# A routed expert stage whose 128x128 transposes leave TensorE: h by transfers and VectorE, x by quarter gathers

**Trace summary.** How to read it: one execution, slowest core, us unless ns; L and a number is a source line. 1 busy time by engine, 2 the same in 40 slices (tenths; PEclk the granted TensorE clock), 3 DMA queues, 4 the chain that set the end, 5 groups by cost and what they waited for, 6 DMA issues and landing times.

```text
span 1009.3 us, 17631 instructions
## 1 busy us (share of the span) xinstructions
PE 984.3 (98%) x5968; PEld 852.7 (84%) x5969; DVE 495.3 (49%) x1003; ACT 435.1 (43%) x756; POOL 136.5 (14%) x171
## 2 busy tenths in 40 slices
PE   6999999999999999999999999999999999999995
PEld 5888888888888888898888988888888888888884
DVE  3653455455455456456366597554223424345553
ACT  2764444444543544534544546333223323335442
POOL 3012101001001001001000002021111211211210
PEclk9999999999999999999999999999999999999998
DMA  8523211112112012012021014146111212452830
GB/s 330 188 104 127 73 32 54 52 35 73 39 40 79 28 47 84 23 52 83 4 71 44 32 43 146 53 175 243 43 42 47 111 42 68 182 200 65 339 125 21
DMA packets 28774, 91.83 MB, mean 91 GB/s; under 512 B 4062, under 2 KB 4190, under 8 KB 23584
## 3 DMA queue, kind: packets, MB, share of 16 engines
q1 hardware_dynamic: 23904, 76.48, 21.4%
q0 software_dynamic: 4800, 14.42, 4.4%
HBM read 78.30 MB, written 13.89 MB: 91 GB/s over the span
## 4 chain that ended last, share of the span: by engine, by line
PE 90%; DVE 4%; ACT 2%; issue 2%; DMA 1%; DVEq 0%; POOL 0%; SPq 0%; ACTq 0%; POOLq 0%
PE ps L1357 25%; PE ps L1340 25%; PE ps L1446 16%; PE ps L1471 13%; PE ps L1253 3%; PE ps L1456 3%; PE ps L1261 2%; PE ps L1430 1%; PE ps L1278 1%; ACT W L692 1%; PE ps L1270 1%; DVE arena L859 1%; DMA arena<-x_rows,arena 1%; DMA arena<-table 1%; DVE W L1074 0%
## 5 line engine op out<-in xcount | busy, mean ns | idle before, releaser
L1357 PE MATMUL ps<-W,GS 128*128 128x512 f32 x1152 | 280.0, 396 | 1.8 <-DVE GS L848 1.8
L1340 PE MATMUL ps<-XS,W 128*128 128x384 f32 x1536 | 278.9, 336 | 2.1 <-DVE XS L811 1.6
L1340 PEld LDWEIGHTS ps<-XS,W 128*128 128x128 f32 x1536 | 269.4, 188 | 8.0 <-DVE XS L811 1.8
L1357 PEld LDWEIGHTS ps<-W,GS 128*128 128x128 f32 x1152 | 212.3, 188 | 51.0 <-issue 3.1
L1446 PE MATMUL ps<-W,XS 128*128 (+1 forms) x696 | 172.4, 397 | 2.4 <-DVE XS L1078 2.4
L844 DVE SCALAR_TENSOR_TENSOR arena<-ps,arena 128x384 f32<-128x384 f32 x128 | 71.1, 556 | 204.3 <-ACT arena L642 204.2
L1471 PE MATMUL ps<-W,XS 128*128 (+1 forms) x696 | 165.7, 393 | 1.2 <-DVE XS L1084 1.2
L638 ACT ACTIVATE arena<-ps 128x384 f32<-128x384 f32 x128 | 62.8, 490 | 221.7 <-PE ps L1340 189.0
L1446 PEld LDWEIGHTS ps<-W,XS 128*128 128x128 f32 x696 | 129.3, 190 | 29.7 <-issue 4.5
L1471 PEld LDWEIGHTS ps<-W,XS 128*128 128x128 f32 x696 | 128.5, 188 | 27.0 <-issue 1.4
L859 DVE CUSTOM_DVE_ANT_0 arena<-arena 128x512 bf16<-128x512 f32 x168 | 118.3, 743 | 0.0
(11 more groups left out here) (167 smaller groups left out, 591.9 us busy)
## 6 DMA issues: line engine op xcount, KB each, us to landing
arena<-w SPq DMA_DIRECT2D x32, 1024.0 KB, 6.3
arena<-kT SPq DMA_DIRECT2D x24, 256.0 KB, 2.9
arena<-qT SPq DMA_DIRECT2D x24, 256.0 KB, 3.3
arena<-v SPq DMA_DIRECT2D x24, 256.0 KB, 4.3
arena<-k SPq DMA_DIRECT2D x24, 256.0 KB, 4.4
x_rows<-arena SPq DMA_DIRECT2D x24, 256.0 KB, 4.9
arena<-w_out SPq DMA_DIRECT2D x4, 1024.0 KB, 5.0
arena<-w_in SPq DMA_DIRECT2D x3, 1024.0 KB, 5.0
```

The costliest lines, as they stand in the source:

```text
L1340: last = pe.matmul(ps_h[g % 2], w_in_s[a][:, g // 4, k_, (g % 4) * P:(g % 4 + 1) * P], xs[half][b][:, k_, :], start=(k_ == 0 and a + b == ...
L1357: last = pe.matmul(ps_x[s], GS[:, g % 2, a, s * P:(s + 1) * P], w_out_s[b][:, g, :], start=(g == 0 and a + b == 0), stop=(g == GF - 1 and ...
```

**Timings so far.**

| What | us |
| --- | --- |
| median of 3 runs | 1010.57 (1010.51 to 1011.48) |
| profiled execution, its own time | 1011.04 |
| its span in the profile | 1009.3 |
| TensorE matmul busy | 984.3 (98%) |
| VectorE busy | 495.3 (49%) |
| ScalarE busy | 435.1 (43%) |
| GpSimd busy | 136.5 (14%) |

**Reference program.**

```python
# q, k, v: (4, 8, 768, 64); 3072 tokens of 512 after attention
def _moe_ref(x, w_in, w_out):                    # 512 -> 2048 -> 512, dense
    g = softplus(x @ w_in)
    return g @ w_out
def _moe2_ref(x, w_gate, w1, w2):                # 8 experts, 512 -> 1024 -> 512
    logits = x @ w_gate
    expert_idx = np.argmax(logits, axis=1)
    gate_w = softmax(logits)[arange(N), expert_idx]
    for e in range(E):
        mask = expert_idx == e
        h = np.maximum(x[mask] @ w1[e], 0.0)
        out[mask] = gate_w[mask, None] * (h @ w2[e])
reference = lambda: _moe2_ref(_moe_ref(_attn_ref(q, k, v), w_in, w_out), w_gate, w1, w2)
# _attn_ref: decayed linear attention, state = gamma*state + k v^T, y = scale * q state
```

**Modification.** TensorE transposes x only for the first four tiles, and h for none. After relu, SyncE issues four transfers per tile that lay h out by quarters of 32 rows in h_q (in the room of GS), and VectorE's 32x32 block transpose writes it into PSUM. From the fifth tile on, x is gathered as four indirect transfers of 128 rows of 128 columns, and one VectorE block transpose of 128x512 finishes it; the indices for that come from a small matmul and a few VectorE steps. The order of w1's and w2's rows is changed on the host to suit. ScalarE, not SyncE, issues the loads of experts 3 to 7, right after its split of the buffer that the load overwrites, and waits there for VectorE's low part. mm2 writes two PSUM banks in turn (the last tile a third), the last y has a buffer of its own, and the kernel asks for 8192 of dynamic DMA scratch. ScalarE and VectorE have a new order of work within a tile.

```diff
+        h_q = GSf[:, 0:FE]
+        y_last = sb("y_last", [P, D], F32)[:]
-        ps_tx, ps_y2 = ps[:, 0, :], ps[:, 5, :]
+        ps_tx = ps[:, 0, :]
+        ps_y2, ps_yl = [ps[:, 5, :], ps[:, 6, :]], ps[:, 7, :]
...
 # SyncE
+            def h_by_quarter(t):
+                sp.wait_ge(s_relu, 2 * t + 2)
+                if t:
+                    sp.wait_ge(s_th, 2 * t)
+                if t >= NT0:
+                    sp.wait_ge(s_hq, 16 * QT * t)
+                for b in range(QT):
+                    sp.dma_start(h_q[b * QL:(b + 1) * QL, :].rearrange("i (a f) -> i a f", a=QT),
+                                 h_sb[:, b * FE // QT:(b + 1) * FE // QT]).then_inc(s_hq, 16)
+
             load_weights(2, 1)
-            load_weights(3, 0)
-            for r in range(4, E):
-                load_weights(r, 0)
-                load_weights(r - 1, 1)
-            load_weights(E - 1, 1)
+            for t in range(TA + 1, NT):
+                h_by_quarter(t)
...
 # GpSimd
+            def gather(t, q):
+                pool.tensor_copy(src_cq[:, q, :], src_q[:, bass.ds(t - TA, 1), :].rearrange("p o b -> p (o b)")).then_inc(s_ic, 1)
+                pool.wait_ge(s_ic, t + 1)
+                pool.sem_inc(s_turn, 1)
+                for b in range(QT):
+                    pool.indirect_dma_start(out=x_in[q][:, b * P:(b + 1) * P], out_offset=None, in_=x_quarters,
+                                            in_offset=bass.IndirectOffsetOnAxis(ap=src_cq[:, q, b:b + 1].bitcast(U32), axis=0),
+                                            bounds_check=quarter_bound, oob_is_err=False).then_inc(s_gx[q], 16)
...
 # ScalarE
             def relu(t, n):
                 act.wait_ge(s_m1, 2 * t + n + 1)
                 if not (isinstance(t, int) and t == 0):
-                    act.wait_ge(s_th, 2 * t)
+                    act.wait_ge(s_hq, 16 * QT * t)
...
                     split_high(visit + 2, bass.ds(par, 1), which)
+                    load_next(visit + 2, which, act.value_load(expert_i[0:1, at1(visit + 3)], min_val=0, max_val=E - 1))
+
+            def load_next(r, which, e):
+
+                raw_w, loaded, split, src = ((raw1, s_r1, s_w1, w1), (raw2, s_r2, s_w2, w2))[which]
+                for p in range(2):
+                    cols = slice(p * HALF // 2, (p + 1) * HALF // 2)
+                    act.wait_ge(split, 2 * r + p + 1)
+                    act.dma_start(raw_w[:, cols], src[bass.ds(e, 1), :, cols].rearrange("o p n -> (o p) n")
+                                  ).then_inc(loaded[p], 16)
+
+            def tile(j, ahead=2):
+                before, after = steer(j - 1), steer(j + 1)
+                relu(j + 1, 0)
+                relu(j + 1, 1)
                 if ahead >= 2:
                     tile_x_high(j + 2)
-                if refills and ahead >= 1:
-                    refill(j + 1, 0, after)
+                refill(j - 1, 1, before)
+                h_high(j + 1)
+                refill(j + 1, 0, after)
...
 # VectorE
+            def tile_x_transposed(t, q, i):
+                dve.wait_ge(s_ulo, t)
+                dve.wait_ge(s_gx[q], landed(t, i))
+                dve.transpose(ps_tx.rearrange("p (t k l) -> p t k l", t=QT, k=KD),
+                              x_in[q].rearrange("p (t l k) -> p t k l", t=QT, k=KD)).then_inc(s_tx, 1)
+            def h_transposed(t):
+                dve.wait_ge(s_hq, 16 * QT * t + 16 * QT)
+                for n in range(2):
+                    if not (isinstance(t, int) and t == 0):
+                        dve.wait_ge(s_tlo, 2 * t + n - 1)
+                    squares = h_q.rearrange("p (a k l) -> p a k l", a=QT, l=QL)[:, :, 4 * n:4 * n + 4, :]
+                    dve.transpose(ps_th[n].rearrange("p (k i a) -> p a k i", a=QT, i=QL), squares).then_inc(s_th, 1)
...
+            def tile(j, q, sc, i, ahead=2):
+                before, after = steer(j - 1), steer(j + 1)
+                if ahead >= 2:
+                    tile_x_transposed(j + 2, q, i)
                 if ahead >= 2:
                     tile_x_low(j + 2)
-                if ahead >= 1:
-                    refill(j + 1, 0, after)
+                refill(j - 1, 1, before)
+                h_transposed(j + 1)
+                h_low(j + 1)
                 scale_y(j, q, sc)
-
+                refill(j + 1, 0, after)
...
 # TensorE
-            def tile(j, q, arrived, ahead=2):
+            def tile(j, q, ahead=1):
                 if ahead >= 1:
                     nvisit, npar = steer(j + 1)
                     mm1(j + 1, 0, nvisit, npar)
-                h_transpose(j, ahead == 0)
-                if ahead >= 1:
                     mm1(j + 1, 1, nvisit, npar)
-                if ahead >= 2:
-                    x_transpose(j + 2, q, arrived)
                 visit, par = steer(j)
-                mm2(j, visit, par)
+                mm2(j, visit, par, ps_y2[q] if ahead else ps_yl)
...
-    nc = bacc.Bacc("TRN2", target_bir_lowering=False, num_devices=1)
+    nc = bacc.Bacc("TRN2", target_bir_lowering=False, num_devices=1, dynamic_dma_scratch_size=8192)
```

More of the change, by code:

```diff
@@ L52 @@
 TJ = TA + TT
+QT = 4
+QL = P // QT
 PIECE = 4 * D
@@ L327, in x_of, with by_quarter, x_pieces, tx_pieces @@
             return a[:, :, cols].rearrange("p (b k) t -> p b k t", b=2)
+        def by_quarter(a):
+            return a.rearrange("p (t k l) -> p k t l", t=QT, k=KD)
+        def x_pieces(a, t):
+            return blk(a, KD) if isinstance(t, int) and t < TA else by_quarter(a)
+        def tx_pieces(a, t):
+            return blk(a, KD) if isinstance(t, int) and t < TA else a.rearrange("p (k t l) -> p k t l", k=KD, t=QT)
+        def landed(t, i):
+            return 16 * (t // 2 + 1) if isinstance(t, int) and t < TA else 16 * (TA // 2) + 16 * QT * i
         def chunk_of(c6):
@@ L539, in _ @@
             stored(EC // SUB)
-            gather(0, 0)
-            gather(1, 1)
+            gather_early(0, 0)
+            gather_early(1, 1)
             pool.wait_ge(s_idx, 1)
             pool.wait_ge(s_tx, 1)
-            gather(2, 0)
-            tile(0, 0)
+            gather_early(2, 0)
+            pool.wait_ge(s_tx, 2)
+            gather_early(3, 1)
+            scatter(0, 0)
             pool.wait_ge(s_tx, 3)
@@ L744, in refill @@
                     split_high(visit + 2, bass.ds(par, 1), which)
-            def tile(j, ahead=2, refills=True):
-                if refills and ahead >= 1:
[L748 to L751, removed]
-                if ahead >= 1:
-                    relu(j + 1, 0)
-                    relu(j + 1, 1)
+                    load_next(visit + 2, which, act.value_load(expert_i[0:1, at1(visit + 3)], min_val=0, max_val=E - 1))
[10 more added lines that the diff above has]
+                relu(j + 1, 1)
                 if ahead >= 2:
                     tile_x_high(j + 2)
-                if refills and ahead >= 1:
-                    refill(j + 1, 0, after)
+                refill(j - 1, 1, before)
+                h_high(j + 1)
+                refill(j + 1, 0, after)
             for j in range(1, TA):
-                tile(j, refills=False)
+                h_high(j)
+                relu(j + 1, 0)
+                relu(j + 1, 1)
+                tile_x_high(j + 2)
                 if j >= TA - 2:
@@ L778, in _ @@
             ending(NT0)
-            h_high(final)
+            act.sem_inc(s_relu, 2 * (NT - NT0))
+            for p in range(2):
+                act.wait_ge(s_r1[p], 16 * E)
+                act.wait_ge(s_r2[p], 16 * E)
         @block.vector
@@ L1167, in _ @@
             tile_x_low(1)
+            spread_lanes()
             dve.wait_ge(s_lg, 1)
@@ L1170, in _ @@
             choose(EC, NCH, late, late_wide)
+            h_transposed(0)
             h_low(0)
@@ L1173, in _ @@
             route_tiles()
-            tile_x_low(2)
             scale_y(0, 0, None)
+            late_slots()
+            h_transposed(1)
+            h_low(1)
             late_indices()
-            h_low(1)
             steering()
@@ L1181, in _ @@
             slot_gates()
+            h_transposed(2)
             h_low(2)
+            tile_x_transposed(4, 0, 1)
             tile_x_low(4)
@@ L1196, in refill @@
                     split_low(visit + 2, bass.ds(par, 1), which)
-            def tile(j, q, sc, ahead=2):
-                if ahead >= 1:
[L1200 to L1203, removed]
+            def tile(j, q, sc, i, ahead=2):
+                before, after = steer(j - 1), steer(j + 1)
+                if ahead >= 2:
+                    tile_x_transposed(j + 2, q, i)
                 if ahead >= 2:
                     tile_x_low(j + 2)
-                if ahead >= 1:
-                    refill(j + 1, 0, after)
+                refill(j - 1, 1, before)
+                h_transposed(j + 1)
+                h_low(j + 1)
                 scale_y(j, q, sc)
+                refill(j + 1, 0, after)
+            h_transposed(TA - 1)
             h_low(TA - 1)
```

(59 more changed lines are left out.)

93 lines of the change are left out of this document (66 added, 27 removed).

**Effect.** Change in run time: +6.0%.

The changed kernel takes 1071.6 us (median of 4 runs, 1068.5 to 1073.4) against 1010.5 us: 1.060 times the time of before, 95% interval 1.057 to 1.063. I had forecast 985 us. From the page of the profile after: span, busy time, parts of the 40 slices, and groups (L1580 is now mm1, L1595 mm2, L1182 and L1159 VectorE's transposes of h and x, L497 the transfers of h).

What follows compares the result with a forecast made beforehand. The prediction took TensorE to bound the expert stage: 1010.6 us less 36 us of transposes, plus 11 us (about 9 for changes of expert, 2 for the stage's start), gives 985 us, with a range of 972 to 1004 us.

Steps and rivals of the forecast that it cites:

- What it takes off TensorE: Expert stage: 0.87 us of h transposes from 29 tiles and 0.44 us of x transposes from 25, 36 us.
- The cost at a change of expert: Tiles where an expert's weights come in: stalls of 1 to 2 us at each of six changes, about 9 us.
- both have room: Expert stage, 45 us window: VectorE has 11.7 to 24.5 us of work and ScalarE 13.1 to 21.2.
- the way of h: From mm1's end to its mm2: relu, transfers, transpose, high and low half within 10.9 us, about 8 us for transfers.
- the stage's start: Start of the expert stage: the added steps of the routing cost 2 us.
- The x part: From the fifth tile: 25 x 0.44 us off TensorE; VectorE's transpose 0.7 us, four GpSimd gathers at 1.05 us each.
- The way to the other side: Most tiles: h transfers queue behind weights, each of 29 waits 1.6 us, 1020 us; chance of slower by over 0.2%: 0.12.

Runs made afterwards that it cites:

- the repaired version: The changed kernel with empty h transfers left out, h of tile 2 sent before tables and weights, and SyncE loading experts 3 to 7 behind h: 1024.3 us.

**Why the prediction was wrong.**

The forecast was 985 us and the kernel took 1071.6.

*What it takes off TensorE: right.* I counted 36 us of transposes on the path. In steady stretches a tile fell from 12.24 to 10.88 us, and the 24 tiles from the sixth on take 31.4 us less once idle times and slow products are left out.

*The cost at a change of expert: the step that failed.* I had read "both have room" from busy shares, had reckoned 8 us free for h's transfers in the way of h (from the end of mm1 over relu, transfers, transpose, high and low half to mm2), and had put 1 to 2 us of stall on each of six changes, 9 us in all. The trace shows, from the sixth tile on, 52.9 us of idle TensorE and 22.8 us of products at a lower granted clock (windows of 45 us with 0.89 of full speed; 24 matmuls in up to 8.49 us for 5.60), 75.7 us. Of this 10.1 us fall at the last tile, whose way of h has only one product to hide behind. Two things were missed.

The first is that the way of h is long and nearly full: from the end of mm1, 0.6 us to the end of relu, 5.7 us until h has landed, 2.1 us for transpose, high and low, in 10.7 us until mm2; 2.3 us are left. The ring that ScalarE closes (high half, relu, transfers, transpose) takes 10.29 us in a tile of 10.88. At a change of expert 3.7 us of ScalarE's and 4.5 us of VectorE's splitting fall into these orders, more than the margin. The old transposes of h took 0.87 us on TensorE and left room for just that: idle times at a change were 0.3 to 0.7 us. When ScalarE got one more register load and two more branches per tile, and nothing else, a kernel of 1002.6 us took 1021.2.

The second, and the main cause, is where the weight loads stand. ScalarE splits the weights, waits for VectorE's low halves, issues the loads, and only then makes relu: at the first change mm1 ended at 783.9 us and relu began at 791.1. I saw that wait and priced it as a stall of 1 to 2 us. Moved to SyncE in front of h, the loads gave nothing (1059.9 us, where mending the tail alone gave 1058.0), as h then waited behind them on SyncE. Moved to SyncE behind h, they gave 25.3 us (1024.3 us with the tail and the start mended too; these two, measured one at a time, would make 1049.6). With a sixteenth of those bytes the same step gives 26.8 us (1056.4 to 1007.6, less the same 22.0), so it is the place and not the traffic. The traffic itself is worth 16.7 us in the repaired version (1007.6 for 1024.3).

*Two terms absent from the sum.* SyncE sends h for all 33 possible tiles, and 29 exist: the empty transfers ran to 1066 us behind a last scatter issued at 1049.4. A branch on the number of tiles alone gave 1058.0 us, so they cost 13.6. And SyncE waits for the steering tables and issues 2 MB of weights before h of tile 2; sending h first gave 1063.2, so that cost 8.4 (I had 2 us for the stage's start). Both can be read from the code and need no trace: for each engine that got new work I should have read what stands before it and after it.

*The x part.* I had booked 25 x 0.44 = 11 us as gain and taken 0.7 us for VectorE's transpose. It takes 1.10 us, stands behind the refill on VectorE and needs four gathers. Put alone on the old kernel it changed nothing (ratio 1.001, 0.9988 to 1.0031), and taken out it made the changed kernel 17.0 us faster (1054.6) and the repaired one 21.7 us faster (1002.6 for 1024.3). It is no fixed price: with the loads issued by ScalarE at a later place, the kernel with the x part took 1053.7 us and the one without it 1066.0. Which part of it costs, the transpose's place, its length or the gathers, is not shown; moving the transpose in front of the refill alone gave nothing (1025.0 for 1024.3; in it VectorE waited 7.0 us at the last tile for quarters of x that no product reads).

*The way to the other side* that I named, transfers of h late in most tiles behind weights, gave 1020 us. The side was right and the mechanism was not: the steady tiles do not wait; the loss sits at the changes, the start and the end.

The main cause in one sentence: work on engines that go in order was put in front of relu, of h's transfers and of the end (25.3 + 8.4 + 13.6 = 47.3 us, undone by placing the same transfers elsewhere and leaving out the empty ones, 1071.6 to 1024.3 us), and the x part cost another 21.7 us. With both gone the idea wins: h by transfers, x on TensorE, takes 1002.6 us, and 1000.1 with h sent in halves, against 1010.1 to 1012.1 us of the kernel before. That is still 15 us and more above the forecast; the 1002.6 us kernel has the x transposes back on TensorE (11 us) and 16.4 us of idle time left.

**What to carry to other kernels.**

When work leaves the bounding engine for a chain over others, draw that chain's length against the time that it has, in a steady tile and in the tile where other work joins; a busy share of 50% says nothing on it. For each engine that issues transfers, read what it waits for before each issue: a wait placed there holds all behind it, and moving it to another engine helps only if nothing urgent stands behind it there either. Check loops over a possible number of tiles for those that never run.

**What the runs showed of the hardware.**

VectorE's 32x32 block transpose of 128x512 float32 into PSUM takes 0.70 us when it reads h_q in runs of 32 elements, and 1.10 us when it reads x with a stride of four elements. The writes differ too (h with a stride of four, x in runs), and no run tries read and write apart.

GpSimd slows down beside VectorE's passes of 2.29 us over two tiles in SBUF. At the first change of expert a copy of 128x4 integers takes 1.66 us (median 0.20) while VectorE works from 784.28 to 788.8, and a gather's issue right behind took 2.31 us (median 1.00). The Trainium skill, "SBUF — State Buffer", SBUF: two separate sides, says that VectorE with two SBUF inputs and a GpSimd instruction that reads SBUF hold their shared port pair in turn for a whole instruction; the copy agrees, it ends at 786.66, 0.1 us after VectorE's first pass. For the gathers the trace shows this: of the 100 issues from 690 us on, the 79 that no such pass overlaps take 1.06 us at most, and the 21 others 1.90 us at the mean and up to 2.67. With four gathers a tile the change meets this more often: in the kernel before, one of 24 issues from 690 us on lay beside such a pass, and the mean of an issue rose from 1.05 to 1.20 us.

Short idle times cost twice. After ten of the eleven idle times of 2.4 to 7.3 us the following 24 matmuls took 7.2 to 8.5 us instead of 5.60; after idle times of 0.3 to 1.8 us they took 5.7. Behind the 4.45 us of the first change the granted clock is 0.50 of full speed (the lower level, 1.2 GHz) from 793.8 to 799.0 us and 0.98 in the next 3 us.
